# Spreading twelve loads and three differences over a window, and naming the exponent's table earlier

### What is the reference?

```python
def _moe_ref(x, w_gate, w_val, w_out, rms_g):        # x: 3072 x 512, w_gate, w_val: 512 x 1536
    xn = x / np.sqrt(np.mean(x * x, axis=-1, keepdims=True) + 1e-06) * rms_g
    g = xn @ w_gate
    return g * (1.0 / (1.0 + np.exp(-g))) * (xn @ w_val) @ w_out      # w_out: 1536 x 512

def _moe2_ref(x, w_in, w_out, g_ln):                 # w_in: 512 x 1024, w_out: 1024 x 512
    h = x @ w_in
    e = np.exp(h - np.max(h, axis=-1, keepdims=True))
    solu = h * (e / (np.sum(e, axis=-1, keepdims=True) + 1e-09))
    mu = np.mean(solu, axis=-1, keepdims=True)
    var = np.mean((solu - mu) ** 2, axis=-1, keepdims=True)
    return (solu - mu) / np.sqrt(var + 1e-06) * g_ln @ w_out
```

### What does the change do?

Three things move; nothing is added but one activation of one element a partition. The twelve loads of batch 0, issued together at point g = 9 of window 7, are issued one at a time at g = 9, 11, ..., 31, with b12 and b22 first and unit by unit. The three differences b22 - b12, made at three points in a row of chunk 4 (g = 28, 29, 30), are made at product P2 of chunks 3, 4 and 5 (g = 24, 31, 38). An activation with Exp on the scratch column `warm` stands behind ScalarE's last work of the down pass.

```diff
     CHUNK_RING = 7
+    FIRST_LOADS = [(name, kp) for kp in range(UNITS) for name in ("b12", "b22")] + [(name, kp) for name in ("b11", "b21") for kp in range(UNITS)]
...
                     sp.wait_ge(xo_lo_ready, PRODUCTS * WINDOWS)
                     acts_are_stored(0)
-                    for name in ("b11", "b12", "b22", "b21"):
-                        for kp in range(UNITS):
-                            load_b(0, name, kp)
+                if m == WINDOWS - 1 and g >= 9 and g % 2 and (g - 9) // 2 < len(FIRST_LOADS):
+                    load_b(0, *FIRST_LOADS[(g - 9) // 2])
...
                 for c in IN2_AT.get(n, ()):
                     in2_high(c)
 
+            act.activation(warm[:], ones[:, 0:1], ACT.Exp)
             act.wait_ge(down_done, unit_done(LAST_UNIT))
             for k in range(3):
                 out2_high(k)
...
-                if m == WINDOWS - 1 and j == FB - 3 and i < UNITS:
-                    make_d(0, P7, i)
+                if m == WINDOWS - 1 and i == P2 and 0 <= j - 3 < UNITS:
+                    make_d(0, P7, j - 3)
```

### What does the profiler show before the change?

One profiled execution on the slowest core, in us unless ns is written; L12 is line 12 of the kernel. 1 busy time (PEld: TensorE's weight loads), 2 busy tenths in 40 slices (PEclk: granted clock), 3 DMA queues, 4 the chain that ended last, 5 costly groups with the idle time before them and its releaser, 6 DMA issues.

```text
span 988.1 us, 15206 instructions
## 1 busy us (share of the span) xinstructions
PE 961.2 (97%) x5494; PEld 851.6 (86%) x5494; DVE 616.2 (62%) x1054; ACT 548.1 (55%) x939; POOL 135.3 (14%) x170
## 2 busy tenths in 40 slices
PE   8979999999999999999999999999999999999998
PEld 5566787886899999999899999999888888888887
DVE  3677886777778663535479877777564454444442
ACT  4554654555456442524346555554687677767765
POOL 4213401102024600000151101010000000000000
PEclk9899999999999999999999999999999999999999
DMA  9746636545142513131733635421411111111100
GB/s 269 201 155 210 186 134 194 164 147 177 74 176 93 192 48 129 48 118 59 261 107 112 240 100 194 165 91 43 160 44 43 43 43 42 42 42 42 43 32 33
DMA packets 82320, 116.03 MB, mean 117 GB/s; under 512 B 7120, under 2 KB 62800, under 8 KB 82256
## 3 DMA queue, kind: packets, MB, share of 16 engines
q1 hardware_dynamic: 76800, 98.79, 30.5%
q0 software_dynamic: 4736, 15.73, 4.5%
q10 hardware_dynamic: 720, 0.66, 0.2%
HBM read 77.41 MB, written 37.75 MB: 117 GB/s over the span
## 4 chain that ended last, share of the span: by engine, by line
PE 84%; DVE 6%; DMA 3%; issue 3%; ACT 2%; SPq 1%; POOL 0%; DVEq 0%; ACTq 0%; POOLq 0%
PE psum L884 10%; PE psum L886 10%; PE psum L887 10%; PE psum L358 8%; PE psum L360 8%; PE psum L359 8%; PE psum L923 6%; PE psum L920 6%; PE psum L922 6%; PE psum L777 3%; PE psum L811 2%; PE psum L964 2%; PE psum L801 2%; PE psum L790 2%; DMA act_dram<-act_buf 1%
## 5 line engine op out<-in xcount | busy, mean ns | idle before, releaser
L884 PE MATMUL psum<-xo_hi,w_hi 128*128 128x384 f32 x560 | 195.4, 349 | 9.7 <-DVE psum L1493 3.9
L886 PE MATMUL psum<-xo_lo,w_hi 128*128 128x384 f32 x560 | 188.6, 337 | 0.0
L887 PE MATMUL psum<-xo_hi,w_lo 128*128 128x384 f32 x560 | 188.6, 337 | 0.0
L884 PEld LDWEIGHTS psum<-xo_hi,w_hi 128*128 128x128 f32 x560 | 106.2, 190 | 15.8 <-DVE xo_lo L1479 3.4
L1102 ACT ACTIVATE xo_hi<-b 128x768 fp32r<-128x768 f32 x84 | 70.8, 846 | 65.4 <-PE psum L923 53.1
L886 PEld LDWEIGHTS psum<-xo_lo,w_hi 128*128 128x128 f32 x560 | 106.1, 189 | 0.8 <-issue 0.3
L887 PEld LDWEIGHTS psum<-xo_hi,w_lo 128*128 128x128 f32 x560 | 106.0, 189 | 0.0
L1373 DVE TENSOR_TENSOR xo_lo<-b,xo_hi 128x768 fp32r<-128x768 f32 x84 | 80.7, 962 | 35.6 <-ACT xo_hi L1102 35.4
L358 PE MATMUL psum<-w_in_hi,x_hi 128*128 128x512 f32 x192 | 76.9, 401 | 1.2 <-ACT h_buf L1223 1.2
L360 PE MATMUL psum<-w_in_hi,x_lo 128*128 128x512 f32 x192 | 74.9, 390 | 0.0
L359 PE MATMUL psum<-w_in_lo,x_hi 128*128 128x512 f32 x192 | 74.9, 390 | 0.0
(11 more groups left out here) (126 smaller groups left out, 2066.4 us busy)
## 6 DMA issues: line engine op xcount, KB each, us to landing
act_dram<-act_buf SPq DMA_DIRECT2D x48, 384.0 KB, 2.4
b<-act_dram SPq DMA_DIRECT2D x48, 384.0 KB, 4.8
kq_buf<-k_t SPq DMA_DIRECT2D x32, 192.0 KB, 2.7
kq_buf<-q_t SPq DMA_DIRECT2D x64, 96.0 KB, 2.9
q_dec<-q_t SPq DMA_DIRECT2D x32, 192.0 KB, 2.4
w_raw<-weights POOLq DMA_DIRECT2D x12, 512.0 KB, 4.4
x_dram<-x_tile SPq DMA_DIRECT2D x4, 1536.0 KB, 5.9
x_tile<-x_dram SPq DMA_DIRECT2D x4, 1536.0 KB, 6.7
```

Source lines behind the costliest of these rows:

```text
L884: pe.matmul(dst, hi[:, cols], xo_hi[:, i, kc, :], start=i in (P1, P7) and kc == 0, stop=False, skip_group_check=True)
L886: pe.matmul(dst, hi[:, cols], xo_lo[:, i, kc, :], start=False, stop=False, skip_group_check=True)
L887: mm = pe.matmul(dst, lo[:, cols], xo_hi[:, i, kc, :], start=False, stop=kc == HK - 1, skip_group_check=True)
```

### How long did it take before?

| what | value |
|---|---|
| time, median of 3 runs | 989.41 us (985.29 to 989.97) |
| the profiled execution | 989.89 us, its span 988.1 us |
| TensorE (PE) busy | 961.2 us, 97% |
| VectorE (DVE) busy | 616.2 us, 62% |
| ScalarE (ACT) busy | 548.1 us, 55% |
| GpSimd (POOL) busy | 135.3 us, 14% |
| granted TensorE clock, 440 to 473 us | 1.00 |
| granted TensorE clock, 491 to 508 us | 0.90 |
| PE busy, 473 to 525 us (window 7) | 48.26 of 52 us, 185 GB/s moved |
| PE busy, 696 to 716 us (start of the third stage) | 18.77 of 20 us |
| `act_dram<-act_buf` store, 384 KB | median 2.4 us from issue to landing, 48 of them |
| `b<-act_dram` load, 384 KB | median 4.8 us, 48 of them |

### Did it help?

Faster: a run takes 0.5% less time than it did.

The changed kernel takes 982.38 us (median of 16 runs, 980.6 to 985.64), the kernel before 987.55 us (median of 16, 984.9 to 990.79). The ratio is 0.995, with a 95% interval of 0.9939 to 0.9962: about 5 us faster. The profiled execution's span is 982.2 us, TensorE is busy for 958.3 us of it (98%).

What follows compares the result with a forecast made beforehand. The prediction took TensorE, busy for 97% of the span, to bound the kernel. Its terms, 2.5 + 1.7 + 1.3 + 1.2 = 6.7 us, less 0.7 us, gave 989.4 - 6.0 = 983.4 us, between 980.8 and 987.5.

Steps and rivals of the forecast that it cites:

- the two likelier outcomes: Whole kernel: faster by over 0.5%, given a chance of 0.60, and within 0.5%, given 0.34.
- first term: Last product window, about 473 to 525 us: TensorE's 2.5 us wait for the buffer of the late store goes.
- second term: Last product window, right behind that wait: about 1.7 us lost to some ten slower matmul steps go.
- third term: Later in that window: TensorE's 1.3 us wait for VectorE, behind with weight subtractions and differences in a row, goes.
- fourth term: Start of the third stage: the exponent's table load moves into a pause; TensorE's 1.2 us wait for h goes.
- allowance of 0.7 us for new waits: Crowded last product window: new small waits take back 0.7 us of the 6.7 us gain.
- way to slower: Three load bursts, each beside a 512 KB weight load, each stall 2.5 + 1.7 us: 995.3 us; slower has chance 0.06.

### Why was the prediction right, and which of its reasons were not?

**The main cause of the measured gain is the spreading of the loads.** With that part alone the kernel took 982.90 us against 987.71, a ratio of 0.9958 (0.9945 to 0.9971), and the whole change gave 0.995 (0.9939 to 0.9962). In the kernel before, one store of activations stood in the queue behind twelve loads of 384 KB and landed 12.35 us after its issue; VectorE waited 4.4 us to overwrite the buffer, and TensorE 2.5 us for VectorE. With the loads spread TensorE waited 0.2 us in that window and was busy for 51.81 of 52 us, before 48.26.

**The time and the direction: right.** Forecast were 983.4 us and 6.0 us of gain; measured were 982.38 us and about 5.2 us (987.55 - 982.38; 4.9 by the ratio). The forecast started from 989.4 us, the median of three runs; sixteen put the kernel before at 987.55. The base was 1.9 us too high and the gain 0.8 us too large, and the two partly cancel: by luck, the time came out closer than its base. The ratio of 0.995 lies on the border between the two likelier outcomes, faster by over 0.5% and within 0.5%.

**The first term, that the 2.5 us wait for the store goes: right.** It went in every kernel with the loads spread. With the burst left as it was, it stayed: 2.6 us with the Exp alone, 2.4 us with the moved differences alone.

**The second term, that 1.7 us of reduced clock behind that wait go: the mechanism right, the size off.** TensorE's clock does fall behind such a wait: repeated additions on VectorE, with no late store, made TensorE wait 3.9 us and lowered the mean granted clock over the runs from 0.9967 to 0.9937; a wait of 6.0 us lowered it to 0.9923. But the fall does not follow every such wait: the profile with only the differences moved shows a wait of 2.4 us and a clock of 1.00 behind it. The mean clock rose from 0.9955 to 0.9965 with the loads spread, about 1 us of 985 (an estimate), where one profile had suggested 1.7. The mean of one kernel is not sharp: it is 0.9958 to 0.9967 in the five kernels of this change without the held store and 0.9949 to 0.9961 in the four with it.

**The third term, that 1.3 us of waiting go because the differences no longer stand in a row: the wait went, but breaking up the row was not what it took.** With the differences left in a row and the loads spread, it went as well, and no gain shows from moving the differences on top of the loads (0.9959 against 0.9958). The row had taken 5.5 us because it ran beside GpSimd's weight sums: a difference took 1.49 us beside them and 0.95 without. Spreading the loads shifted the weight sums against the row, so that it took 3.8 us and fitted. This is read from the timelines of both engines; no run moved GpSimd's sums alone. The forecast's own remedy works too: with the late store left in place, the moved differences shorten the wait to 0.2 us. Whether that alone gains time is open (986.33 against 987.71 us by the medians, but a ratio of 0.9999, 0.9984 to 1.0014).

**The fourth term, 1.2 us from the table load: right by the rows.** The Exp named in the pause took ScalarE's load of 1.28 us off the path; the work behind the first exponent moved forward by 1.25 us more than the work ahead of it, and TensorE's wait for the copies of h fell from 1.2 to 0.3 us. By time alone this part is at the edge of what can be measured: 986.58 against 987.71 us, interval 0.9965 to 1.0003. The Trainium skill, "ScalarE: Activation LUTs", section "What ACT_TABLE_LOAD costs", gives 1283 ns for the load, which the trace agrees with, and another 1380 ns of drain for a switch; here the conversion ahead of the load ends 0.02 us before it, the exponent starts 0.02 us behind it, and 1.25 us were gained, so the drain does not show.

**The allowance of 0.7 us for new waits: about right.** 0.4 us of small waits stand in the window after the change.

**The way to slower, bursts of three and four loads that each hold a store: the bursts came, the holding did not.** In the changed kernel the loads left in groups of one, four, three and four, and the stores between 479 and 502 us landed after 2.7 to 5.3 us. Even eight loads in one burst, with the other four behind the next store, held no store for over 7.6 us and gave 982.41 us.

A count that sized two of the runs, not the forecast, failed: one load ahead of the store was read as 0.83 us (12.35 less 2.4, over twelve). The queue had already worked for 6.7 us while the loads were issued. Counted from the start of the burst, each transfer of 384 KB took 1.4 to 1.5 us. So the burst moved right behind a store, which by the wrong count had to be free, still made the next store take 9.7 us and measured 987.31 us, no gain.

### What carries over to other kernels?

When a store with a deadline shares a queue with prefetches, count the bytes that stand ahead of it from the start of the burst and hold that against the slack of the buffer. Here a store may take 8 us, which eight loads of 384 KB leave it and twelve do not, and a burst cut to eight gave the same time as the spread loads. A table load in the chain of waits can be put into the last pause ahead of it by an activation of one column; look for all such loads, not one (five of them more were worth 3.5 us here). A second wait can hang on the first through the timing of a third engine, as the 1.3 us did here through GpSimd; remove the first alone and look again before building anything for the second.

### What did the runs show of the hardware?

- Behind a wait of TensorE the granted clock may fall, but not every time: in the kernel before it fell to 0.58 of full speed between 494 and 497 us (matmul steps at 1.2 in place of 2.4 GHz for most of it). Behind waits of 2.4 to 2.6 us it fell in two of three profiles, behind one of 1.9 us in one (0.55 from 506 to 509 us, with the burst of loads issued three points later), and the mean over the runs was 0.9967 without such a wait, 0.9937 with one of 3.9 us and 0.9923 with one of 6.0 us. A single profile can over- or understate this term.
- Two engines on SBUF operands slow each other: 0.95 to 1.49 us for a 128x768 difference on VectorE, 0.73 to 1.33 us for a 128x256 sum on GpSimd beside such differences. A change in the timing of transfers moved this overlap, and a wait of 1.3 us of TensorE went with it.
- Transfers of 384 KB behind one another took 1.40 to 1.51 us each, counted from the first issue of the burst (18.2 and 19.05 us for thirteen, 13.6 us for nine, with GpSimd's weight loads among them).
- Issuing gets slower within a burst: the twelve loads took 6.6 us to issue in one place and 8.4 us in another, the last of them 2.1 us, where one alone takes 0.38.
